# One-core attention and mixer kernel: the first batch's token product formed ahead of the verdict, its work in another order, and thirteen unread identity products ahead of the first scores

## The edit

Kernel lines below are those of the kernel before unless "in the changed kernel" is said. In batch 0:

- PE forms 13 products of ident with ident into bank at0 before the first scores; nothing reads them.
- PE's `tokens(0)` doesn't wait for x_ready: the j = 0 half of h1 waits for x_lo chunk by chunk, then PE counts the verdict, forms the j = 1 half, and waits for x_ready only before the u blocks.
- The turning of k is a slot of its own (turned) and stands behind kv instead of ahead of it in batch 0.
- ACT's loop does blocks and the sigmoids ahead of x_full and x_h. It rounds piece 1 behind the last chunk, and piece 2 behind h1 instead of ahead of it.
- DVE updates the state ahead of the next scans, takes piece 1's rest ahead of the flag, and piece 2's behind h1; judge_y doesn't wait for x_h.
- SP loads pieces 0 and 1 behind the last k of batch 0 instead of among the chunk loads.
- Four memsets go from DVE to POOL, with a semaphore of their own (second_pads); starts and ends are set later on POOL.
- The recomputation, which runs only where the verdict is bad, also forms h1 again on DVE from rows that ACT loads.

```diff
@@ sync @@
-            for n, (load, c) in enumerate(((f_load, 0), (q_load, 0), (k_load, 0), (f_load, 1), (q_load, 1), (k_load, 1))):
+            for n, load in enumerate((f_load, q_load, k_load)):
                 sp.wait_ge(pads, n + 1)
-                load(0, c)
+                load(0, 0)
+            for n, load in enumerate((f_load, q_load, k_load)):
+                sp.wait_ge(second_pads, n + 1)
+                load(0, 1)
...
             f_load(0, 4)
-            weight_load(0)
...
             q_load(0, 5)
+            k_load(0, 5)
+            weight_load(0)
             weight_load(1)
-            k_load(0, 5)
@@ gpsimd @@
-            pool.memset(starts[:, :, :], P_FLOOR).then_inc(consts, 1)
...
+            for tile, pad in ((f_raw[1], PAD_LOGIT), (q_raw[1], 0.0), (k_raw[1], 0.0), (k_raw_2, 0.0)):
+                pool.memset(tile[:, :, :], pad).then_inc(second_pads, 1)
             pool.memset(ends[:, :, :], 0.0).then_inc(consts, 1)
+            pool.memset(starts[:, :, :], P_FLOOR).then_inc(consts, 1)
@@ tensor @@
+            def keep_busy(dst, n):
+
+                for _ in range(n):
+                    pe.matmul(dst[:, 0:P], ident[:, :], ident[:, :], start=True, stop=True)
+
             def tokens(b):
-                wait(pe, x_ready, b + 1)
+                if not is_first(b):
+                    wait(pe, x_ready, b + 1)
                 wait(pe, h2_lo, NIT * b)
                 pe.wait_ge(even_lo, 1)
                 for j in range(TK):
+                    if is_first(b) and j:
+                        slot(0, "count", 0)
                     for c in range(NCH):
+                        if is_first(b) and j == 0:
+                            wait(pe, x_lo, c + 1)
...
+                if is_first(b):
+                    wait(pe, x_ready, 1)
                 pe.wait_ge(odd_lo, 1)
...
-            pe.wait_ge(consts, 10)
+            pe.wait_ge(consts, 9)
+            keep_busy(at0, 13)
             slot(0, "scores", 0)
+            slot(0, "turned", 0)
             for c in range(NCH):
                 if c + 1 < NCH:
                     slot(0, "scores", c + 1)
                 slot(0, "kv", c)
+                if c + 1 < NCH:
+                    slot(0, "turned", c + 1)
                 slot(0, "out", c)
-            slot(0, "count", 0)
@@ scalar @@
             def mixed(b, nxt):
-                if is_first(b):
-                    rounded_weights(2)
...
+                if is_first(b):
+                    rounded_weights(2)
                 for i in range(NU):
...
             for c in range(1, NCH):
                 slot(0, "scores", c)
+                slot(0, "blocks", c - 1)
+                if c + 3 < NCH:
+                    slot(0, "decays", c + 3)
                 slot(0, "out", c - 1)
...
-                if c in (3, 4):
-                    rounded_weights(c - 3)
+                if c == 4:
+                    rounded_weights(0)
             slot(0, "out", NCH - 1)
+            act.wait_ge(consts, 11)
+            rounded_weights(1)
             settle(0)
@@ vector @@
                 slot(0, "scores", c)
+                if c:
+                    slot(0, "out", c - 1)
                 if c + 2 < NCH:
                     slot(0, "decays", c + 2)
-                if c:
-                    slot(0, "out", c - 1)
             slot(0, "judge_p", 0)
             rest_of_weights(0)
             slot(0, "judge_y", 0)
+            rest_of_weights(1)
             slot(0, "flag", 0)
```

More of the change, by code:

```diff
@@ L120, in build @@
         mark = sb("mark", [P, 1], F32, early)
+        redone = sb("redone", [P, 1], F32, early)
         chunked = ExitStack()
@@ L134, in build @@
         recur.close()
+        redo = ExitStack()
+        r_x = sb("r_x", [P, TG, DM], F32, redo)
+        r_w = sb("r_w", [P, TK, TG], F32, redo)
+        redo.close()
         early.close()
@@ L235, in build @@
         for c in range(NCH):
-            SLOTS[3 * c + 3].append(("scores", c))
+            SLOTS[3 * c + 3] += [("scores", c), ("turned", c)]
             SLOTS[3 * c + 5] += [("kv", c), ("out", c)]
@@ L341, in _ @@
             q_load(0, 2)
[L342 removed]
+            sp.wait_ge(second_pads, 4)
             k_load(0, 2)
@@ L524, in slot @@
                     mm.then_inc(scores, 1)
-                    if c + 1 < NCH:
-                        if is_first(b):
[L527 to L532, removed]
+                if what == "turned" and c + 1 < NCH:
+                    if is_first(b):
+                        wait(pe, k_rows, c)
+                    else:
+                        wait(pe, states, NKV * b + c)
+                    for p in range(NPR):
+                        mm = pe.transpose(at0[:, p * P:(p + 1) * P], k_of(b, c)[:, p, :], ident[:, :])
+                    mm.then_inc(kr_t, 1)
                 if what == "kv" and c + 1 < NCH:
@@ L776, in recurrence @@
                     wait(act, r_stores, g * 128 + 128)
+                if is_first(b):
+                    act.wait_ge(h1_ps, TK)
                 for c in range(NCH):
@@ L782, in recurrence @@
                 act.wait_ge(r_dve, 5 + NG + NCH)
+                if is_first(b):
+                    with act.Fori(0, NG) as g:
+                        wait(act, r_dve, g + (5 + NG + NCH))
+                        act.sem_inc(passed, 1)
+                        act.dma_start(r_x[:, :, :], y_dram[bass.ts(g, TG), :].partition_broadcast(P)).then_inc(r_rows, 16)
+                        for j in range(TK):
+                            act.dma_start(r_w[:, j, :], w_tok1[bass.ts(g, TG), j * P:(j + 1) * P].rearrange("t j -> j t"),
+                                          allow_slow_non_contiguous=True).then_inc(r_rows, 16)
+                    act.wait_ge(r_dve, 5 + NG + NCH + NG)
                 for s in (r_loads, r_stores, r_rows, r_dve):
@@ L1001, in recurrence @@
                     dve.memset(mark[:, :], 0.0).then_inc(r_dve, 1)
+                if is_first(b):
+                    dve.wait_ge(h1_ps, TK)
                 for c in range(NCH):
@@ L1005, in recurrence @@
                                       ALU.subtract).then_inc(r_dve, 1)
+                if is_first(b):
+                    done = 5 * TG * NG
+                    h1 = [mix[TOK1_BANK[j]][:, 0:DM] for j in range(TK)]
+                    for j in range(TK):
+                        dve.memset(h1[j], 0.0).then_inc(r_step, 1)
+                    with dve.Fori(0, NG) as g:
+                        wait(dve, r_rows, 16 * NCH + 16 * (TK + 1) + g * (16 * (TK + 1)))
+                        for t in range(TG):
+                            n = g * (TK * TG) + (done + TK * t)
+                            for j in range(TK):
+                                wait(dve, r_step, n + (TK + j))
+                                dve.scalar_tensor_tensor(h1[j], r_x[:, t, :], r_w[:, j, t:t + 1], h1[j],
+                                                         ALU.mult, ALU.add).then_inc(r_step, 1)
+                        wait(dve, r_step, g * (TK * TG) + (done + TK * TG + TK))
+                        dve.memset(redone[:, :], 0.0).then_inc(r_dve, 1)
                 dve.sem_clear(r_act)
@@ L1027, in mixed @@
                                              ALU.max, ALU.subtract).then_inc(h1_lo, 1)
+                if is_first(b):
+                    rest_of_weights(2)
                 for i in range(NU):
@@ L1070, in residual @@
                     residual_low(b, half, d)
-            for i in range(2):
-                for tile, pad in ((f_raw, PAD_LOGIT), (q_raw, 0.0), (k_raw, 0.0)):
-                    dve.memset(tile[i][:, :, :], pad).then_inc(pads, 1)
+            for tile, pad in ((f_raw, PAD_LOGIT), (q_raw, 0.0), (k_raw, 0.0)):
+                dve.memset(tile[0][:, :, :], pad).then_inc(pads, 1)
             begin, end = edges_of(0)
```

24 lines of the change are left out of this document (9 added, 15 removed).

## What the kernel has to compute

```
state = f[:, :, t, :, None] * state + einsum('bhd,bhe->bhde', k[:, :, t], v[:, :, t])
y[:, :, t] = einsum('bhd,bhde->bhe', q[:, :, t], state)
...
h = maximum(xt @ w_tok1, 0.0) @ w_tok2          # xt: x turned, (4, 384, 768)
u = x + h.transpose(0, 2, 1)
z = u + maximum(u @ w_ch1, 0.0) @ w_ch2
...
out = (hid * gate) @ w_out                      # hid = relu(z @ w_in), gate: sigmoid of a 3-tap convolution over time
```

## Baseline

| what | value |
|---|---|
| median of 3 runs | 687.57 us (685.21 to 688.81) |
| the profiled execution's own time | 687.24 us |
| its span in the trace | 685.5 us |
| PE busy | 660.6 us, 96% of the span |
| DVE, ACT, POOL busy | 385.7, 242.6, 141.7 us |
| mean granted TensorE clock | 0.993 |

### Profiler output for the unedited kernel

The page is one execution under the profiler, slowest core; times in us unless marked ns, Lnnn a source line. Parts: engine busy times, 40 slices in busy tenths (PEclk is TensorE's granted clock), DMA queues, the critical chain, the costliest instruction groups (busy, mean ns, idle before and its releaser), DMA issues.

```text
span 685.5 us, 13052 instructions
## 1 busy us (share of the span) xinstructions
PE 660.6 (96%) x5120; PEld 639.8 (93%) x5120; DVE 385.7 (56%) x545; ACT 242.6 (35%) x506; POOL 141.7 (21%) x131
## 2 busy tenths in 40 slices
PE   3969999999999999999999999999999999999995
PEld 3869999999999999999999999999999999999995
DVE  8855866523554641464572331312886866876774
ACT  2644443422333331323332221121443543543432
POOL 5630232511123240132233234052020000000000
PEclk9989999999999999999999999999999999999999
DMA  8764521103221210512211154130013103100101
GB/s 173 186 167 123 152 70 47 59 24 107 77 62 50 90 38 1 162 35 71 64 52 36 58 198 182 47 116 0 1 70 139 70 0 139 70 1 3 67 1 69
DMA packets 51787, 52.74 MB, mean 77 GB/s; under 512 B 4272, under 2 KB 46512, under 8 KB 51728
## 3 DMA queue, kind: packets, MB, share of 16 engines
q1 hardware_dynamic: 50816, 48.78, 23.7%
q0 software_dynamic: 912, 3.16, 1.6%
HBM read 37.76 MB, written 14.16 MB: 76 GB/s over the span
## 4 chain that ended last, share of the span: by engine, by line
PE 92%; ACT 2%; DVE 2%; issue 1%; SPq 1%; DMA 1%; DVEq 0%; ACTq 0%
PE bank L502 80%; PE bank L522 3%; PE bank L552 3%; PE bank L559 2%; PE bank L541 2%; PE bank L531 2%; PE bank L588 1%; SPq L283 1%; DVE conv_acc L1126 1%; DMA f_raw<-in_f_t 1%; ACT w_tok_h L750 0%; ACT x_full L743 0%; ACT h_h L805 0%; DVE g_sb L1104 0%; ACT state_blocks L732 0%
## 5 line engine op out<-in xcount | busy, mean ns | idle before, releaser
L1038 DVE SCALAR_TENSOR_TENSOR h_l<-bank,h_h 128x384 fp32r<-128x384 f32 x96 | 52.4, 550 | 167.3 <-ACT h_h L821 167.3
L821 ACT ACTIVATE h_h<-bank 128x384 fp32r<-128x384 f32 x96 | 47.2, 491 | 190.8 <-PE bank L502 190.8
L502 PE MATMUL bank<-h_h,w_ch_h 128*128 128x384 f32 x288 | 100.4, 349 | 0.0
L502 PE MATMUL bank<-h_h,w_ch_l 128*128 128x384 f32 x288 | 96.6, 335 | 0.0
L502 PE MATMUL bank<-u_h,w_ch_l 128*128 128x384 f32 x288 | 96.4, 335 | 0.0
L502 PE MATMUL bank<-u_h,w_ch_h 128*128 128x384 f32 x288 | 96.2, 334 | 0.0
L502 PE MATMUL bank<-u_l,w_ch_h 128*128 128x384 f32 x288 | 96.2, 334 | 0.0
L442 POOL TENSOR_TENSOR q_sc<-q_raw,p_sb 128x512 f32<-128x512 f32 x24 | 30.8, 1284 | 183.1 <-DVE p_sb L923 178.1
L1126 DVE SCALAR_TENSOR_TENSOR conv_acc<-h_sb,conv_sb,conv_acc 128x768 f32<-128x768 f32 x64 | 65.8, 1029 | 2.3
L502 PE MATMUL bank<-w_out_h,g_h 128*128 128x384 f32 x192 | 64.3, 335 | 1.6 <-ACT g_h L901 1.6
L502 PE MATMUL bank<-h_l,w_ch_h 128*128 128x384 f32 x288 | 65.5, 334 | 0.0
(11 more groups left out here) (109 smaller groups left out, 1191.7 us busy)
## 6 DMA issues: line engine op xcount, KB each, us to landing
f_raw<-in_f_t SPq DMA_DIRECT2D x48, 96.0 KB, 2.7
q_raw<-in_q_t SPq DMA_DIRECT2D x48, 96.0 KB, 2.5
k_raw<-in_k_t SPq DMA_DIRECT2D x48, 96.0 KB, 2.5
v_nat<-in_v_rows SPq DMA_DIRECT2D x24, 192.0 KB, 2.6
stage<-in_moe_w_ch SPq DMA_DIRECT2D x6, 768.0 KB, 4.8
z_scratch_h<-stage SPq DMA_DIRECT2D x24, 192.0 KB, 1.9
z_scratch_l<-z_out SPq DMA_DIRECT2D x24, 192.0 KB, 1.9
z_h<-z_scratch_h SPq DMA_DIRECT2D x4, 1152.0 KB, 5.6
```

What stands on the lines that cost most here:

```text
L502: mm = pe.matmul(dst, stationary(a), moving(c), start=start and n == 0, stop=stop and n == len(parts_) - 1, **kw)
L821: act.activation(h2_hl[0][n % 2][:, :], mix[3 + n % 2][:, 0:HALF], ACT.Relu).then_inc(h2_hi, 1)
L1038: dve.scalar_tensor_tensor(h2_hl[1][n % 2][:, :], mix[3 + n % 2][:, 0:HALF], 0.0, h2_hl[0][n % 2][:, :].bitcast(F32), ALU.max, ALU.subtrac ...
```

## Expected

PE was taken as the bound from u's first product (53.54 us) on, everything before it a delay. Gains 4.7 + 5.6 = 10.3, less 0.2 for hops, 10.1, from 687.24 gave 677.1 us; range 675.0 to 681.5.

## On the chip

New time over old: 0.9929, so faster.

Six runs of the changed kernel gave 682.24 us as median (680.36 to 682.32), six of the kernel before 687.13 us. The ratio is 0.9929, with a 95% interval of 0.9914 to 0.9945: 4.9 us less. The forecast was 677.1 us, with a range of 675.0 to 681.5. The profiled execution took 682.23 us, its span is 680.5.

What follows compares the result with a forecast made beforehand.

Steps and rivals of the forecast that it cites:

- T: End of chunk 5's last block product, 40.30 us in the kernel before; the prediction split the time before u there.
- The gain of 5.6 us: From T to the first product of u: 13.24 us was to become 7.6, including 1.8 us of clock.
- the verdict part: Around the verdict: h1's first half no longer waits for judge, count, flag and branches; claimed gain 5.6 us.
- Piece 2 cost nothing: Behind h1: rounding piece 2 there delays u's low parts, costed at nothing, with 3.6 us of cover.
- low end: Chunks up to T: PE stays at 1.2 GHz as long as before, T = 38.6, gain 1.7 us.
- the 4.7 us of the sum: Chunks up to T: gain with PE fast and DVE the bound, T = 35.6.
- I take the high end.: Chunks up to T: identity products lift PE's clock and it stays up despite later gaps; gain 4.7 us.
- the first rival: Before the scores: clock isn't lifted or falls again; gain 7.3 us, 679.9 us; chance 0.33.
- The low end's clock: Chunks from 13.94 to 33.95: PE at 1.2 GHz as long as before, the same work in another order.
- The moved weight loads I cost at nothing.: SP queue: piece 0, issued at some 24 us, lands by 31, ahead of its rounding at 32.6 or 35.6.
- The rival with a late weight piece: Before T: piece 0 landing at 36 rather than 31 moves T by 3 to 4 us, 680 to 684 us; chance 0.05.
- One rounding less: ACT chain from chunk 3's out to T: one rounding fewer is most of the low end's 1.7 us gain.

Runs made afterwards that it cites:

- e4_verdict_only: Kernel before with only the token product freed from x_ready, the count between its halves and the moved rests and rounding of pieces 1 and 2; 682.31 us, ratio 0.9929.
- e8_no_verdict: Changed kernel with the token product waiting for x_ready again, count ahead of it, piece 1's rest behind the flag, h1 not formed again; 687.16 us, ratio 1.0012.
- e3_busy20: Changed kernel with 20 identity products instead of 13 ahead of the first scores; 682.58 us, ratio 0.9936.
- e6_fill: Changed kernel with 20 identity products, 6, 2, 2, 2, 2 more ahead of later scores, and weight loads behind v of chunk 3; 677.43 us, ratio 0.9869.
- e10_fill_gap1: Changed kernel with 20 identity products, 6 more ahead of the second chunk's scores only, and weight loads behind v of chunk 3; 677.04 us, ratio 0.9852.
- e1_no_busy: Changed kernel without the 13 unread identity products; 683.21 us, ratio 0.9956.
- e5_orders: Changed kernel without identity products and with the old weight loads, keeping the new orders and memsets; 681.66 us, ratio 0.9933.
- e7_w_behind_v3: Changed kernel with weight pieces 0 and 1 loaded behind v of chunk 3 instead of ahead of it; 680.31 us, ratio 0.9898.
- e12_turns: Changed kernel with weight loads behind v of chunk 3 and 28 transposes of ident in place of the 13 identity products; 680.34 us, ratio 0.9896.
- e9_fill_w_first: Changed kernel with 20 identity products and 6, 2, 2, 2, 2 more ahead of later scores, weight loads ahead of v of chunk 3; 683.09 us, ratio 0.9942.
- e2_sp_old: Changed kernel with the loads of weight pieces 0 and 1 put back among the chunk loads; 680.60 us, ratio 0.9907.

## Afterwards

### Why the prediction was wrong

**Behind T it was right.** 7.72 us against 7.6. The last x_l ended at T + 2.5 (T + 2.7), the count began at T + 3.6 (its end was put at T + 3.5), and x_ready came at 46.84 + 0.06, T + 6.1 (T + 6.6). The gain of 5.6 us measured 5.5, and e4_verdict_only and e8_no_verdict show that it is the verdict part's. Piece 2 cost nothing, as said. PE did wait 0.28 us for the rest of w_tok1, which the prediction had not.

**Ahead of T it was wrong, at both ends.** The forecast was T = 35.6, at the low end 38.6; measured 40.76. So the 4.7 us of the sum came to -0.5.

- *"I take the high end."* The step that failed is the clock between the identity products and the chunks. The products did lift it, and they delayed nothing. But "after them PE idles for 0.5 to 4 us, and then works with small gaps" was taken as harmless. The trace of before already held a case against this: around the verdict, PE with 0.9 us of work in about 4.5 us had lost the clock. It was lost behind a gap of 2.14 us here, and behind one of 1.74 in e3_busy20. This is the first rival, to which 0.33 was given. That the rest of the step was sound shows in e6_fill and e10_fill_gap1, T = 35.98 and 35.55, where the gap is filled and v stands ahead of the weights.
- *The low end's clock.* It assumed that the clock would come up at the same moment as before. In the changed kernel it did so between 26 and 27, before by 25.77, and chunk 1's last products ran slow: 1.39 us lost between the second and the fourth scores. Across the traces this varies. Without identity products, the block products of that chunk ran fast with the old orders (0.84 us before and in e4_verdict_only) and slow with the new (1.51 in e1_no_busy and e5_orders); with them and the new orders they were fast in e8_no_verdict, whose clock came up between 24 and 25. So whether the orders have a part in it is open. A bound of a slow case has to leave room for it.
- *"The moved weight loads I cost at nothing."* Their own arrival was looked at, and it was in time. What lies behind them in the SP queue, v of chunk 3, wasn't. It cost 1.0 us of waiting in the changed kernel, and 1.0 to 1.2 us against e7_w_behind_v3 at the same mean clock. The rival with a late weight piece named the wrong tile.
- *The orders.* "One rounding less" gave 1.16 us, about as said, and the start 0.9 us instead of 0.3. In the slow case they were all that was left, and the two losses above ate them.

So the low end's 38.6, plus 1.4 for the clock, 1.0 for v and 0.5 for what else the stretch from the fourth to the sixth scores lost, less 0.6 at the start, comes to 40.9, beside the measured 40.76. The prediction's range ended at 681.5, with 1.5 us of scatter on the first rival alone; that the rival could come together with a late transfer, and did, wasn't in it.

### What to carry to other kernels

Work that keeps TensorE's clock up pays only if it reaches to the next real work and through the next gap as well: 20 unread products ahead of the chunks gave nothing more than 13, while 20 and 6 gave 3 us beside e7_w_behind_v3. A reordering that is hidden behind a slow engine shows its worth once that engine is fast (nothing clear of the noise against some 4 us here), so such edits are to be judged together. When a large load is moved in a queue, look at what stands behind it, not only at when it lands itself.

### What the runs showed of the hardware

- The column of the granted clock can read 1.00 at the start of a trace while the durations are those of 1.2 GHz (scores of 2.08 us from 9.6 to 21 us in e1_no_busy, where every window of 1 us up to 56 us reads 1.00). After a recorded change it agrees with the durations. At the start, go by the durations.
- Transposes with the identity lifted the clock (e12_turns). The Trainium skill, "TensorE: Matmul & The Clock Gate", Part 4 on the PE-mode transpose, says that they don't count as activity in the same way. This trace differs, for a dense run of them; the measurement decides. The prediction drew on that rule; its forecast didn't hang on it, since products lifted the clock too (0.21 to 0.11 us from start to start in the changed kernel).
- Gaps of 0.29 to 0.70 us left the clock up in e10_fill_gap1; one of 1.50, of 1.74, of 2.14 and of 3.10 us was followed by a fall (e12_turns, e3_busy20, the changed kernel, e9_fill_w_first). Behind gaps of 1.23 us in e2_sp_old and 1.38 in e12_turns the scores still took 1.16 us. The work around a gap differs among these, so they give no limit.
- The load of v for chunk 3, 192 KB, took 5.3 to 7.4 us to land behind the two of 768 KB on the same queue (five traces), and 3.5 to 4.2 us in the kernel before, e7_w_behind_v3, e4_verdict_only and e5_orders.
